# Clustered attention with two MLPs: similarity tiles and turned matrices between weightings with v of 66 weight columns

## The edit

v and its low part are now used with 66 weight columns for both kinds of head: 64 of v, then one column that gives the row sum and one more beside it. The tensor keeps its 128 columns. The copies out of PSUM and the rows that they read follow from it. In the loop, the unit `s == 1` computes its score first and then puts one similarity tile in front of each of its six weighting matmuls; its guard tile comes last. `turn_onehot` moves from ahead of the guards and the score to the place ahead of `weigh_lo`, and from head 4 on `turn_max` moves behind the guard of place 2, also ahead of `weigh_lo`.

```diff
+    V_COLS = D + 2
...
                 for e in range(2):
-                    ones, zeros = v_hi[:, e, :, (1 - e) * D:(2 - e) * D], v_lo[:, e, :, (1 - e) * D:(2 - e) * D]
+                    ones, zeros = v_hi[:, e, :, D:V_COLS], v_lo[:, e, :, D:V_COLS]
                     pool.memset(ones.bitcast(F32), 1.0).then_inc(v_set, 1)
                     pool.memset(zeros.bitcast(F32), 0.0).then_inc(v_set, 1)
...
-                    rounded(v_hi[:, e, :, e * D:(e + 1) * D], v_raw[:]).then_inc(v_hi_made, 1)
+                    rounded(v_hi[:, e, :, 0:D], v_raw[:]).then_inc(v_hi_made, 1)
...
-                    rest(v_lo[:, e, :, e * D:(e + 1) * D], v_raw[:], v_hi[:, e, :, e * D:(e + 1) * D]).then_inc(v_ready, 1)
+                    rest(v_lo[:, e, :, 0:D], v_raw[:], v_hi[:, e, :, 0:D]).then_inc(v_ready, 1)
...
                     for i in range(PAIR):
                         hi = probs_hi[:, g % P_RING, i]
-                        pe.matmul(pv(a), v_hi[:, e, s * PAIR + i], hi, start=(s == 0 and i == 0), stop=False)
-                        pe.matmul(pv(a), v_lo[:, e, s * PAIR + i], hi, start=False, stop=False)
+                        if beside is not None:
+                            sim_tile(beside, 2 * i)
+                        pe.matmul(pv(a, V_ROWS), v_hi[:, e, s * PAIR + i, 0:V_COLS], hi, start=(s == 0 and i == 0), stop=False)
+                        if beside is not None:
+                            sim_tile(beside, 2 * i + 1)
+                        pe.matmul(pv(a, V_ROWS), v_lo[:, e, s * PAIR + i, 0:V_COLS], hi, start=False, stop=False)
...
                     for i in range(PAIR):
-                        last = pe.matmul(pv(a), v_hi[:, e, s * PAIR + i], probs_lo[:, g % P_RING, i],
+                        if beside is not None:
+                            sim_tile(beside, 2 * PAIR + i)
+                        last = pe.matmul(pv(a, V_ROWS), v_hi[:, e, s * PAIR + i, 0:V_COLS], probs_lo[:, g % P_RING, i],
                                          start=False, stop=(s == TH - 1 and i == PAIR - 1))
...
                 for g in range(WRITTEN_OUT * U, UNITS + LAG):
                     n, s = g // U, g % U
+                    if s == 1 and n + 3 < N:
+
+                        score(g)
+                        sim_free(n + 3)
+                        weigh_hi(g - LAG, n + 3)
+                        weigh_lo(g - LAG, n + 3)
+                        guards(n, s, 2)
+                        continue
                     weigh_hi(g - LAG)
                     if g < UNITS:
+                        guards(n, s, 1)
+                        score(g)
+                        if turned(n, s) and n < HALVED - 1:
+                            turn_max(*turned(n, s))
+                        guards(n, s, 2)
+                        if turned(n, s) and n >= HALVED - 1:
+                            turn_max(*turned(n, s))
                         if s == 0 and n + 2 < N:
                             turn_onehot(n + 2)
-                        guards(n, s, 1)
-                        score(g)
-                        if s == 1 and n + 3 < N:
-                            sim(n + 3)
-                        if turned(n, s):
-                            turn_max(*turned(n, s))
-                        guards(n, s, 2)
...
                     if e == 0:
-                        act.activation(xu[:, p % 2, cols], pv(a), ACT.Copy).then_inc(pv_taken, 1)
+                        act.activation(xu[0:D + 1, p % 2, cols], pv(a, slice(0, D + 1)), ACT.Copy).then_inc(pv_taken, 1)
                     else:
-                        act.activation(rows[:, cols], pv(a, slice(0, 1)), ACT.Copy)
-                        act.activation(xu[64:128, p % 2, cols], pv(a, slice(64, P)), ACT.Copy).then_inc(pv_taken, 1)
+                        act.activation(rows[:, cols], pv(a, slice(D, D + 1)), ACT.Copy)
+                        act.activation(xu[64:128, p % 2, cols], pv(a, slice(0, D)), ACT.Copy).then_inc(pv_taken, 1)
```

More of the change, by code:

```diff
@@ L733, in _, with sim_free @@
             def _(pe):
-                def sim(m, tiles=range(T)):
+                def sim_free(m):
                     pe.wait_ge(qk_loaded[m % 2], 16 * (m // 2) + 16)
@@ L742, in sim, with sim_tile @@
                         pe.wait_ge(sim_taken, m)
[L743 to L747, removed]
+                def sim_tile(m, t):
+                    made = pe.matmul(sim_at(m, t), raw[:, m % 2, t * P:(t + 1) * P], cent_t[:, head_of(m)],
+                                     start=True, stop=True)
+                    if t == T - 1:
+                        made.then_inc(sim_made, 1)
+                def sim(m):
+                    sim_free(m)
+                    for t in range(T):
+                        sim_tile(m, t)
                 def turn_onehot(m):
@@ L842, in score, with weigh_hi @@
                     score_b(g)
-                def weigh_hi(g):
+                V_ROWS = slice(0, V_COLS)
+                def weigh_hi(g, beside=None):
                     n, u = g // U, g % U
@@ L860, in weigh_hi, with weigh_lo @@
                         hi = probs_hi[:, g % P_RING, i]
-                        pe.matmul(pv(a), v_hi[:, e, s * PAIR + i], hi, start=(s == 0 and i == 0), stop=False)
-                        pe.matmul(pv(a), v_lo[:, e, s * PAIR + i], hi, start=False, stop=False)
-                def weigh_lo(g):
+                        if beside is not None:
[4 more added lines that the diff above has]
+                        pe.matmul(pv(a, V_ROWS), v_lo[:, e, s * PAIR + i, 0:V_COLS], hi, start=False, stop=False)
+                def weigh_lo(g, beside=None):
                     n, u = g // U, g % U
```

## The computation

```python
q_assign = np.argmax(np.einsum('bhsd,hcd->bhsc', q_n, c_n), axis=-1)
k_assign = np.argmax(np.einsum('bhsd,hcd->bhsc', k_n, c_n), axis=-1)
mask = q_assign[:, :, :, None] == k_assign[:, :, None, :]
scores = np.where(mask, scale * np.matmul(q, k.transpose(0, 1, 3, 2)), -1000000000.0)
attn = np.exp(scores - np.max(scores, axis=-1, keepdims=True))
attn = attn / (np.sum(attn, axis=-1, keepdims=True) + 1e-09)
attn_out = np.matmul(attn, v)
...
h = x @ w_in;  g = np.maximum(h, 0.0) + alpha * np.minimum(h, 0.0);  x = g @ w_out
h = x @ w_in;  g = P(h) / (Q(h) + 1e-06);  out = g @ w_out      # second MLP, P cubic, Q quadratic
```

## Where the time went without the edit

| | before |
|---|---|
| median of 3 runs | 774.39 us (774.12 to 774.91) |
| the profiled execution, time | 774.27 us |
| its span in the profile | 772.4 us |
| TensorE matmul busy | 764.4 us (99%) |
| TensorE weight loads busy | 659.3 us (85%) |
| VectorE busy | 534.9 us (69%) |
| ScalarE busy | 465.7 us (60%) |
| GpSimd busy | 295.0 us (38%) |
| 90 to 150 us: matmul / loads / VectorE / ScalarE / GpSimd busy, of 60 | 60.00 / 58.90 / 49.32 / 48.30 / 52.77 us |
| 150 to 210 us: the same | 60.00 / 58.84 / 50.11 / 47.90 / 53.34 us |
| granted clock of TensorE | 1.00 throughout |

### Its profile

The page is one execution under the profiler, slowest core; times in us unless marked ns, Lnnn a source line. Parts: engine busy times, 40 slices in busy tenths (PEclk is TensorE's granted clock), DMA queues, the critical chain, the costliest instruction groups (busy, mean ns, idle before and its releaser), DMA issues.

```text
span 772.4 us, 11285 instructions
## 1 busy us (share of the span) xinstructions
PE 764.4 (99%) x3750; PEld 659.3 (85%) x3751; DVE 534.9 (69%) x800; ACT 465.7 (60%) x722; POOL 295.0 (38%) x330
## 2 busy tenths in 40 slices
PE   8999999999999999999999999999999999999998
PEld 5998999999999888888888888888888888888886
DVE  6888878878874544353343534379988798879886
ACT  4776777878887110121111332388988888888886
POOL 7886988988983798000000355420000000000000
PEclk9999999999999999999999999999999999999999
DMA  7645374474422323000000243300000100010001
GB/s 214 190 121 152 103 194 134 122 199 127 108 83 76 95 90 110 1 0 0 0 0 0 68 123 92 99 29 1 0 2 1 54 0 0 0 54 1 1 0 55
DMA packets 30311, 52.16 MB, mean 68 GB/s; under 512 B 9181, under 2 KB 11322, under 8 KB 30266
## 3 DMA queue, kind: packets, MB, share of 16 engines
q1 hardware_dynamic: 30266, 51.59, 23.8%
HBM read 29.40 MB, written 3.19 MB: 42 GB/s over the span
## 4 chain that ended last, share of the span: by engine, by line
PE 97%; DVE 1%; POOL 1%; issue 0%; ACT 0%; DVEq 0%; POOLq 0%
PE ps L218 34%; PE ps L1295 17%; PE ps L1281 17%; PE ps L784 5%; PE ps L817 4%; PE ps L869 4%; PE ps L861 4%; PE ps L830 4%; PE ps L862 4%; PE ps L744 2%; DVE row_max L1132 1%; PE ps L882 1%; POOL op_b L672 0%; POOL op_b L673 0%; PE ps L762 0%
## 5 line engine op out<-in xcount | busy, mean ns | idle before, releaser
L224 ACT ACTIVATE g_hi<-g_f_corr 128x512 fp32r<-128x512 f32 x95 | 60.0, 632 | 206.3 <-PE ps L1281 189.2
L228 DVE TENSOR_TENSOR g_lo<-g_f_corr,g_hi 128x512 fp32r<-128x512 f32 x95 | 68.4, 720 | 78.4 <-ACT g_hi L224 78.4
L1000 ACT ACTIVATE probs_hi<-ps 128x768 fp32r<-128x768 f32 x96 | 78.1, 814 | 50.6 <-PE ps L830 49.9
L1132 DVE TENSOR_REDUCE row_max<-ps 128x1 fp32r<-128x768 f32 x96 | 90.9, 948 | 22.4 <-PE ps L784 22.0
L218 PE MATMUL ps<-x_hi,w_hi_b 128*128 (+1 forms) x264 | 102.7, 389 | 0.0
L218 PE MATMUL ps<-x_lo,w_hi_b 128*128 (+1 forms) x264 | 102.7, 389 | 0.0
L218 PE MATMUL ps<-x_hi,w_lo_b 128*128 (+1 forms) x264 | 102.7, 389 | 0.0
L1528 POOL TENSOR_TENSOR w_lo_b<-stage,w_hi_b 128x512 fp32r<-128x512 f32 x44 | 57.8, 1322 | 45.5 <-ACT w_hi_b L1414 43.7
L236 DVE TENSOR_SCALAR g_f_corr<-ps,alpha_c 128x512 f32<-128x512 f32 x48 | 36.0, 750 | 52.9 <-PE ps L218 52.8
L416 DVE TENSOR_TENSOR probs_lo<-ps,probs_hi 128x768 fp32r<-128x768 f32 x64 | 60.6, 947 | 12.4 <-ACT ps L1003 12.2
L416 POOL TENSOR_TENSOR probs_lo<-probs,probs_hi 128x768 fp32r<-128x768 f32 x32 | 58.8, 1837 | 19.9 <-ACT probs L1003 19.9
(11 more groups left out here) (155 smaller groups left out, 1938.0 us busy)
## 6 DMA issues: line engine op xcount, KB each, us to landing
stage<-in_moe_w_in SPq DMA_DIRECT2D x27, 256.0 KB, 2.6
stage<-in_moe_w_out SPq DMA_DIRECT2D x27, 256.0 KB, 2.8
g_f_corr<-in_qk SPq DMA_DIRECT2D x16, 384.0 KB, 3.5
op_a<-head_hi SPq DMA_DIRECT2D x32, 192.0 KB, 3.1
v_raw<-in_v SPq DMA_DIRECT2D x16, 192.0 KB, 2.4
op_b<-head_hi SPq DMA_DIRECT2D x16, 192.0 KB, 2.9
op_b<-head_lo SPq DMA_DIRECT2D x16, 192.0 KB, 3.0
scratch<-spread SPq DMA_DIRECT2D x16, 192.0 KB, 3.8
```

The lines of the kernel that those rows point to most:

```text
L224: act.activation(g_hi[:, j % 2], g_f[:, j % 2], ACT.Copy).then_inc(g_hi_made, 1)
L228: dve.tensor_tensor(g_lo[:, j % 2], g_f[:, j % 2], g_hi[:, j % 2].bitcast(F32), ALU.subtract)\
L1000: act.activation(probs_hi[:, g % P_RING], scores(g), ACT.Exp, scale=SCALE).then_inc(exp_hi_made, 1)
L1132: dve.tensor_reduce(row_max[:, t:t + 1], guard_at(m, t), AX.XY, ALU.max).then_inc(guard_taken, 1)
```

## A guess before measuring

TensorE, busy without a gap from 90 to 210 us, was taken as the bound. Six heads give 2.5 us, five 0.5, the last 0.3: 3.3, less 0.2, so 3.1 us; predicted 771.3 us, range 769.6 to 773.7.

## On the chip

About level: a run takes 0.31% more time than it did.

The changed kernel takes 777.45 us (median of 7 runs, 776.48 to 779.22) where the kernel before, run on the same chips, takes 774.98 us (7 runs, 774.12 to 776.37). The ratio is 1.0031, with a 95% interval of 1.002 to 1.0041: it is slower by 2.5 us. The profiled execution took 776.48 us, with a span of 774.6 us against 772.4.

What follows compares the result with a forecast made beforehand.

Steps and rivals of the forecast that it cites:

- each of the six tiles is followed by a short load, 0.31 us less a head: Similarity tiles before weightings: a 66-column load takes 52 ns less than 128 columns, 6 x 0.052 = 0.31 us per head.
- turned ones and turned maximum, 0.05 us each: Moved turned matrices: the pair behind takes 0.40 us against 0.35; some 0.05 us saved each, per head.
- five heads keep only 0.1 us, because GpSimd's subtraction leaves the score 0.08 us, and the tiles wait 0.1 us for VectorE: After odd heads: GpSimd's probs_lo and VectorE's guard reduction limit score and tiles; five heads keep about 0.1 of 0.41 us.
- I take off 0.2 us for smaller waits: Whole kernel: an allowance of 0.2 us for smaller waits, lowering the summed gain from 3.3 to 3.1 us.
- The strongest way to the other side: Second pair's score waits for VectorE, tiles for the guard, eleven heads: 5.5 us lost against 4.8 gained, ending at 775.1.
- the full gain of 0.41 us each: Heads with tiles before weightings: tiles' 0.31 us plus some 0.05 each for turned ones and turned maximum, 0.41 per head.
- 0.3 us more from the last heads: Last heads, beyond the eleven with tiles in front of weightings: a further gain of 0.3 us.

## Afterwards

### Why the prediction was wrong

771.3 us was predicted, and 777.45 measured. The main cause is a wait that the prediction did not have: once in each of eleven heads TensorE now stands about 0.3 us in front of a guard matmul. In its new order the second pair's unit does its guard last, so the low weighting no longer lies between that guard and the next pair's. VectorE needs three operations (1.6 us) behind the first guard before the second may start. In the traces that unit takes 2.40 us against 2.09 before, 0.31 x 11 = 3.4 us. With the first of the three operations halved in nine of the heads and every TensorE instruction left as it was, the excess over the kernel before fell from 2.5 us to 0.2 us (774.48 against 774.25 us). So this wait is what makes the kernel slower than before, and without it the change still gains nothing where 3.1 us were forecast: that part of the miss lies in the sizes below.

- Step "each of the six tiles is followed by a short load, 0.31 us less a head": right. With 128 weight columns in the new order a head took 0.32 us more, and a load of 66 columns lasts 137 ns, where 136 was estimated.
- Step "turned ones and turned maximum, 0.05 us each": the matmuls behind them take 0.35 in place of 0.40 us, as was said. But a plain unit, with nothing turned and no tile, takes 2.10 us in place of 2.08, and with 128 columns in the same order 2.08 again, so most of those 0.1 us a head are given back. Why is open. With the shortened operation, which removes the guard's wait, the heads that have no other wait (5, 7, 9 and 11) are 0.25 us shorter than before, where 0.41 was forecast.
- Step "five heads keep only 0.1 us, because GpSimd's subtraction leaves the score 0.08 us, and the tiles wait 0.1 us for VectorE": that these heads would wait was right by luck, since the score does not wait for GpSimd. The buffer in question had been released by ScalarE over 3 us earlier, and the low weighting, which does need GpSimd's result, started 0.6 us after GpSimd had ended. What happens instead is that in heads 6, 8, 10 and 12 the score that now comes first waits 0.26 us for VectorE's subtraction, which ScalarE's two copies late in an odd head have delayed. The first tile waits 0.09 us for the reduced guard, as was said. With the guard's wait removed by the shortened operation these four heads are still 0.09 us longer than before, and not 0.1 shorter; head 4 is 0.21 us shorter.
- Step "I take off 0.2 us for smaller waits": this is the step that failed. The guard's wait alone is 3.4 us. Of the guard's place, last in its unit, the prediction said nothing: it followed the score and the tiles that move forward, and not the distance from the guard that moves back to the next one that waits for it. The trace of the kernel before shows that guard 0.27 us behind VectorE's last operation. A guard that had waited started 0.15 us behind it, so 0.12 us of this was room, and the reorder takes away 0.35. The missing 0.23 us, and 0.08 us more in the guard's own pair of matmuls, make up the 0.31.
- "The strongest way to the other side" had the time right in its direction, 775.1 us, but named other waits: the score for VectorE and the tiles for the guard, in all eleven heads at 0.5 us. Between heads 4 and 12 those cost 0.35 us in four heads only.
- Heads 2 and 3 were counted in the sum with the full gain of 0.41 us each. They lose 1.0 us together in the profiled execution, where VectorE takes two guards in some units and TensorE already stood still before the change. The units in which the third pair's guard waits are 0.6 us longer together, the two units ahead of each 0.7 us, and the others 0.35 us shorter. The prediction read no row of these heads.
- Step "0.3 us more from the last heads": nothing came of it. From head 13 on the two profiled executions take the same time within 0.1 us.
- The measured median is 1.0 us above the profiled execution. Three of the seven executions of the changed kernel show a mean granted clock of 0.996 to 0.998, but two others at 1.000 took 777.3 and 777.5 us, so the clock is not all of it. With the tiles put back, a trace shows how a fall can come about: a VectorE operation of two elements a partition met one of GpSimd and took 1.77 us in place of 0.16, TensorE stood for 1.10 us, and its clock was at 0.50 for over 3 us; head 3 took 2.9 us longer. Where the changed kernel's own clock fell was not traced, and moving the small operations did not end the falls; this part stays open.

The full ledger of the profiled executions: spans 2.2 us apart; the start 0.25 us earlier, heads 2 and 3 1.0 us longer, heads 4 to 12 1.5 us longer (9 x 0.165, of which the guard's wait is 9 x 0.31 = 2.8, less a gain of 1.3), nothing after that. The start is no effect of the change: with the same instructions up to head 2 it varies by 0.9 us between the changed kernel's trace and the one with the shortened operation.

### What to carry to other kernels

When a reorder moves work on a saturated engine, list for every moved instruction also who starts the next wait behind it: here the guard that moved back by 0.35 us had 0.12 us of room to the next user of its banks, and each wait cost 0.31 us. Before an engine is named as the one that holds a buffer, look in the rows at what it reads: GpSimd's subtraction reads `probs` and not the score's buffer. An exposed weight load costs less when it loads fewer columns, and the straight line through two measured loads sizes that well, but the gain is only as large as the smallest slack that the other engines leave in the same loop. A tiny VectorE operation in a tight stretch belongs where GpSimd is idle.

### What the runs showed of the hardware that was not expected

- VectorE's operation on 128 x 2 elements takes 0.16 us alone and 1.77 us when GpSimd's subtraction on 128 x 768 elements (1.84 us) has begun 0.09 us ahead of it. It takes 0.93 us behind a GpSimd operation on 128 x 384 elements (1.0 us). Where it began 0.20 us ahead of GpSimd's, in the changed kernel, it took 0.16 us.
- TensorE's granted clock fell from 1.00 to 0.50 after a stretch (68 to 70 us) in which it was busy for 0.90 of 2 us, and was at 1.00 again from 75 us on, in the kernel with the tiles put back.
- A guard that waits for VectorE starts 0.15 us after VectorE's last operation ends, in each of the heads 4 to 12 of the changed kernel.
- With 66 weight columns for v a plain unit of twelve matmuls of 384 columns takes 2.10 us, with 128 columns in the same order 2.08, although every load lies behind a matmul in both. With 66 columns and the second pair's unit in its old order two such units take 2.08 and 2.12 us.
